# Recurrent attention and two feed-forward blocks on one core: the first chunk rebuilt, and products of both batches at one place

**Trace summary.** How to read it: one execution, slowest core, us unless ns; L and a number is a source line. 1 busy time by engine, 2 the same in 40 slices (tenths; PEclk the granted TensorE clock), 3 DMA queues, 4 the chain that set the end, 5 groups by cost and what they waited for, 6 DMA issues and landing times.

```text
span 589.8 us, 13805 instructions
## 1 busy us (share of the span) xinstructions
PE 555.5 (94%) x5908; PEld 486.9 (83%) x5908; DVE 291.8 (49%) x554; ACT 246.8 (42%) x538; POOL 105.2 (18%) x131
## 2 busy tenths in 40 slices
PE   5678978999999999999999999999999999999997
PEld 4567867888988898898889999888888888888885
DVE  3859848773675378456835477412132121322211
ACT  3264685447526552843375456322232222322222
POOL 4824502262046015402500000000000000000000
PEclk8559999999999999999999999999999999999999
DMA  9124253102110201120000910000001000010001
GB/s 261 57 87 143 82 144 87 34 3 54 39 34 3 66 29 35 28 66 3 2 4 12 409 66 1 1 0 1 0 1 54 1 0 1 0 55 0 1 0 54
DMA packets 10669, 28.35 MB, mean 48 GB/s; under 512 B 1840, under 2 KB 4848, under 8 KB 9840
## 3 DMA queue, kind: packets, MB, share of 16 engines
q1 hardware_dynamic: 10208, 26.88, 14.1%
q10 hardware_dynamic: 400, 0.58, 0.4%
HBM read 24.51 MB, written 2.36 MB: 46 GB/s over the span
## 4 chain that ended last, share of the span: by engine, by line
PE 75%; ACT 10%; DVE 8%; issue 4%; DMA 1%; POOL 1%; ACTq 0%; DVEq 0%
PE v_ps L935 8%; PE g_ps L935 8%; PE v_ps L937 7%; PE g_ps L937 7%; PE g_ps L936 7%; PE v_ps L936 7%; PE o_ps L941 7%; PE o_ps L935 4%; PE o_ps L937 4%; PE o_ps L936 4%; PE o_ps L942 3%; PE a_ps L852 3%; ACT arena L513 3%; ACT arena L521 2%; DVE w_lo L341 2%
## 5 line engine op out<-in xcount | busy, mean ns | idle before, releaser
L792 DVE TENSOR_TENSOR hid<-v_ps,hid 128x256 f32<-128x256 f32 (+1 forms) x108 | 55.4, 513 | 199.7 <-PE v_ps L937 179.6
L629 ACT ACTIVATE h_both<-hid 128x256 fp32r<-128x256 f32 (+1 forms) x108 | 52.7, 488 | 156.0 <-DVE hid L792 155.9
L613 ACT ACTIVATE hid<-g_ps 128x256 f32<-128x256 f32 (+1 forms) x108 | 49.1, 454 | 141.4 <-PE g_ps L937 141.1
L935 PE MATMUL g_ps<-x_hi,w_hi 128*128 128x256 f32 (+1 forms) x324 | 105.7, 326 | 0.9 <-DVE w_lo L341 0.9
L935 PE MATMUL v_ps<-x_hi,w_hi 128*128 128x256 f32 (+1 forms) x324 | 105.2, 325 | 0.4 <-DVE hid L792 0.4
L937 PE MATMUL v_ps<-x_hi,w_lo 128*128 128x256 f32 (+1 forms) x324 | 103.1, 318 | 0.3 <-issue 0.3
L936 PE MATMUL v_ps<-x_lo,w_hi 128*128 128x256 f32 (+1 forms) x324 | 103.0, 318 | 0.0
L936 PE MATMUL g_ps<-x_lo,w_hi 128*128 128x256 f32 (+1 forms) x324 | 103.0, 318 | 0.0
L937 PE MATMUL g_ps<-x_hi,w_lo 128*128 128x256 f32 (+1 forms) x324 | 103.0, 318 | 0.0
L459 POOL TENSOR_TENSOR arena<-arena 112x256 f32<-112x256 f32 x82 | 79.9, 992 | 86.3 <-PE a_ps L852 75.4
L941 PE MATMUL o_ps<-h_both,w_hi 128*128 128x512 f32 x216 | 82.1, 410 | 3.0 <-DVE w_lo L341 2.7
(11 more groups left out here) (72 smaller groups left out, 700.0 us busy)
## 6 DMA issues: line engine op xcount, KB each, us to landing
x<-wts SPq DMA_DIRECT2D x18, 384.0 KB, 5.4
arena<-wts SPq DMA_DIRECT2D x6, 1152.0 KB, 11.0
arena<-w_t SPq DMA_DIRECT2D x6, 448.0 KB, 3.5
arena<-r_t SPq DMA_DIRECT2D x12, 192.0 KB, 3.2
arena<-v_s SPq DMA_DIRECT2D x6, 384.0 KB, 3.1
arena<-k_t SPq DMA_DIRECT2D x5, 448.0 KB, 3.8
out<-x SPq DMA_DIRECT2D x4, 384.0 KB, 3.4
out<-x SPq DMA_DIRECT2D x3, 256.0 KB, 2.2
```

Of the source, the lines that this page charges most:

```text
L613: nc.scalar.activation(hid[:, i % 2, 0:width(n)], g_ps[:, 0:width(n)], ACT.Copy if ITEMS[n][0] else ACT.Silu).then_inc(gated_done, 1)
L629: nc.scalar.activation(h_part(i, h_hi), hid[:, i % 2, 0:width(n)], ACT.Copy)\
L792: nc.vector.tensor_tensor(both, v_ps[:, 0:width(n)], both, ALU.mult).then_inc(hid_done, 1)
L935: nc.tensor.matmul(o, w_hi[w][:, f], hi, start=start, stop=False)
```

**Timings so far.**

- median of 3 runs: 592.18 us
- the profiled execution: 591.63 us, span 589.8 us
- PE busy (TensorE matmuls): 555.5 us, 94% of the span
- DVE (VectorE): 291.8 us, 49%
- ACT (ScalarE): 246.8 us, 42%
- POOL (GpSimd): 105.2 us, 18%
- granted TensorE clock, mean: 0.971
- chain that ended last, by engine: PE 75%, ACT 10%, DVE 8%, issue 4%

**Task.**

```
def _attn_ref(r, k, v, w, u):        # B 2, H 8, S 768, D 48
    for t in range(S):
        cur = einsum('bhd,bhe->bhde', u[None] * kt, vt)
        y[:, :, t] = einsum('bhd,bhde->bhe', rt, state + cur)
        state = wt[:, :, :, None] * state + einsum('bhd,bhe->bhde', kt, vt)

def _moe_ref(x, w_gate, w_val, w_out, rms_g):   # 1536 tokens, 384 -> 1536 -> 384
    xn = x / sqrt(mean(x * x, -1) + 1e-06) * rms_g
    g = xn @ w_gate
    return (g / (1 + exp(-g)) * (xn @ w_val)) @ w_out

def _moe2_ref(x, w_a, w_b, w_out):
    return ((x @ w_a) * (x @ w_b)) @ w_out

x = attention output as (B * S, H * D); result = _moe2_ref(_moe_ref(x))
```

**Patch.** The first chunk gets a plan of slots of its own (`FIRST`, against `STEADY` for the others). Its inputs are ordered anew: w after r, and the weight loads wait for k and w. ScalarE loads its table ahead of the data, and half of the first scaling of k by u is done by VectorE. The first chunk's products with v go to a PSUM bank for each batch, its squares to a buffer for each batch, the squares are taken ahead of the evictions, VectorE evicts, and TensorE sums the squares over four matmuls in place of VectorE's reduction. Six weight steps' high parts are split ahead, not four. In all chunks the k transposes of both batches stand in one slot, and so do the products with v; in the chunks between the first and the last the state products follow them at once. These go to one bank for both batches, and the state update is one pass over both. The numbers of dummy matmuls between levels and after attend, `WARM_LEVEL` and `WARM_TAIL`, are 0.

```diff
-LEVEL_AT = 0
-LEVEL_END = LEVEL_AT + 2 * NL
-R_FLAT_AT = (13, 14)
-DIAG_AT = (12, 14)
-ATTEND_AT = (16, 18)
-K_TOKEN_AT = (17, 19)
-SUM_AT = (18, 21)
-STATE_AT = 25
-FIRST_STATE = 32
-MEAN_AT, MS_AT, NEWTON_AT, NORM_AT = 23, 24, 26, 28
-SPLIT_AT = 29
+STEADY = dict(diag=(9, 11), r_flat=(13, 13), k_token=15, kt_copy=(15, 16), attend=18, evict=(18, 19),
+              sums=(19, 21), s_update=22, mean=22, inverse=23, newton=25, norm=27, split=28)
+FIRST = dict(diag=(9, 13), r_flat=(None, None), k_token=15, kt_copy=(20, 21), attend=16, evict=(17, 18),
+             sums=(18, 19), s_update=33, mean=19, inverse=20, newton=22, norm=24, split=25)
 BONUS_AHEAD = 33
 
-WARM_FIRST, WARM_BETWEEN = 12, 14
+WARM_FIRST, WARM_LEVEL, WARM_TAIL, WARM_BETWEEN = 12, 0, 0, 14
 CONSTS = C + T + NM * T // 2
 STEP_W = 2 * DM
 NSTEPS = 3 * NJ // 2
@@ -110,9 +103,8 @@
 
 ORDER2 = sorted(range(NSTEPS), key=free_step)
 
-EARLY_HI = (6, 7, 8, 9)
-EARLY_LO = (17, 19, 22, 32)
-EARLY = len(EARLY_HI)
+EARLY_HI = (2, 3, 4, 5, 6, 7)
+EARLY_LO = (12, 13, 14, 15)
...
+        def y_bank(q, c):
+
+            return (a_ps[0] if q else o_ps[0]) if c else y_ps
+
+        def squares_of(q, c):
+
+            return first_squares if c and q == 0 else squares
+
+        def mean_bank(q):
+            return (y_ps if q else o_ps[1])[:, 0:N]
...
-                sp.dma_start(ww, w_t[q]).then_inc(w_in, 16)
+                if q:
+                    sp.dma_start(ww, w_t[q]).then_inc(w_in, 16)
...
+                if q == 0:
+                    sp.dma_start(ww, w_t[q]).then_inc(w_in, 16)
...
+            sp.wait_ge(k_in, 16)
+            sp.wait_ge(w_in, 16)
...
+            nc.gpsimd.memset(ones[:], 1.0).then_inc(ones_set, 1)
...
+            def square(q, c):
+
+                act.wait_ge(y_done, chunk_n(q, c))
+                if q and c:
+                    act.wait_ge(sq_summed, chunk_n(q, 0))
+                elif q:
+                    act.wait_ge(sq_summed, chunk_n(q - 1, B - 1))
+                yy = y_bank(q, c)[0:ROWS, :].rearrange("p (g t) -> p g t", g=PAIRS)
+                nc.scalar.activation(squares_of(q, c), yy, ACT.Square).then_inc(squared, 1)
+
+            def evict(q, c):
+
+                act.wait_ge(y_done, chunk_n(q, c))
+                if c == 0:
+                    act.wait_ge(xlo_done, KD * q)
+                t = slice(c * C, (c + 1) * C)
+                yy = y_bank(q, c)[0:ROWS, :].rearrange("p (g t) -> p g t", g=PAIRS)
+                nc.scalar.activation(y3[0:ROWS, t], yy[:, KD, :], ACT.Copy)
+                nc.scalar.activation(xr[0:ROWS, :, t], yy[:, 0:KD, :], ACT.Copy).then_inc(y_copied, 1)
...
-                for p in range(PAIRS):
+                for p in range(PAIRS if q else PAIRS // 2):
...
+            act.dma_start(ucol[:], u_col).then_inc(u_in, 16)
             act.dma_start(kk, k_t[0]).then_inc(k_in, 16)
-            act.dma_start(ucol[:], u_col).then_inc(u_in, 16)
             act.dma_start(consts[:], shape_consts).then_inc(consts_in, 16)
+            act.wait_ge(ones_set, 1)
+            nc.scalar.activation(hid[:, 0, 0:1], ones[:, 0:1], ACT.Abs_reciprocal_sqrt)
...
-            nc.vector.memset(ones[:], 1.0).then_inc(ones_set, 1)
-
             nc.vector.memset(rr[ROWB // 2:ROWB, 0], 0.0).then_inc(zeroed, 1)
             nc.vector.memset(rr[0:ROWB, 1], 0.0).then_inc(zeroed, 1)
             nc.vector.memset(rr[ROWB:ROWS, 0], 0.0).then_inc(zeroed, 1)
+            dve.wait_ge(u_in, 16)
+            dve.wait_ge(k_in, 16)
+            for p in range(PAIRS // 2, PAIRS):
+                last = nc.vector.tensor_scalar(ku[:, p:B * PAIRS:PAIRS, :], kk[:, p:B * PAIRS:PAIRS, :],
+                                               ucol[:, p:p + 1], None, ALU.mult)
+            last.then_inc(ku_first, 1)
             nc.vector.memset(y_ps[:], 0.0).then_inc(zeroed, 1)
+            nc.vector.memset(o_ps[0][:], 0.0).then_inc(zeroed, 1)
...
+            def update_state(q):
+
+                dve.wait_ge(u_done, chunk_n(q, B - 1))
+                dve.wait_ge(y_done, chunk_n(q, B - 1))
+                up = a_ps[1][:, 0:B * PAIRS * D].rearrange("p (g e) -> p g e", g=B * PAIRS)
+                both = st.rearrange("p c g e -> p (c g) e")
+                for rows in HALF:
+                    own = both[rows, :, rows]
+                    tot = block_products(C)[rows].rearrange("p (g o) -> p g o", o=1)\
+                        .broadcast_to([D, B * PAIRS, D])
+                    ins = nc.vector.tensor_tensor(own, own, tot, ALU.mult)
+                link(ins)
+                for rows in HALF:
+                    own = both[rows, :, rows]
+                    last = nc.vector.tensor_tensor(own, own, up[rows], ALU.add)
+                last.then_inc(s_upd, B)
+
+            def first_evict(c):
+
+                dve.wait_ge(squared, chunk_n(0, c))
+                t = slice(c * C, (c + 1) * C)
+                yy = y_bank(0, c)[0:ROWS, :].rearrange("p (g t) -> p g t", g=PAIRS)
+                nc.vector.tensor_copy(y3[0:ROWS, t], yy[:, KD, :])
+                nc.vector.tensor_copy(xr[0:ROWS, :, t], yy[:, 0:KD, :]).then_inc(y_copied, 1)
...
-                        pe.wait_ge(s_upd, chunk_n(q - 1, c))
+                        pe.wait_ge(squared, chunk_n(q - 1, B - 1))
+                        pe.wait_ge(s_upd, chunk_n(q - 1, B - 1))
                     else:
+                        pe.wait_ge(ku_first, 1)
...
             def state_product(q, c):
-                pe.wait_ge(kt_copied, chunk_n(q, c))
+                pe.wait_ge(kt_copied, chunk_n(q, B - 1))
                 for h in range(H):
                     p, half = divmod(h, 2)
                     rows = HALF[half]
-                    last = nc.tensor.matmul(a_ps[c][rows, p * D:(p + 1) * D], ktok[:, c, p, rows],
+                    at = (c * PAIRS + p) * D
+                    last = nc.tensor.matmul(a_ps[1][rows, at:at + D], ktok[:, c, p, rows],
                                             vv[:, c, h * D:(h + 1) * D], start=True, stop=True)
                 last.then_inc(u_done, 1)
...
-                    else:
-                        pe.wait_ge(zeroed, 5)
-                else:
-                    pe.wait_ge(squared, chunk_n(q, c - 1))
+                if q == 0:
+                    pe.wait_ge(zeroed, 5)
+                elif c and q < NQ - 1:
+                    pe.wait_ge(kt_copied, chunk_n(q, 0))
                 for p in range(PAIRS):
-                    o = y_ps[:, p * C:(p + 1) * C]
+                    o = y_bank(q, c)[:, p * C:(p + 1) * C]
...
+            def first_sum(c):
+
+                pe.wait_ge(squared, chunk_n(0, c))
+                for p in range(PAIRS):
+                    ins = nc.tensor.matmul(mean_bank(0)[:, c * C:(c + 1) * C], ones[0:ROWS, :],
+                                           squares_of(0, c)[:, p, :], start=p == 0, stop=p == PAIRS - 1)
+                    if p == PAIRS - 2:
+                        ins.then_inc(sq_summed, 1)
+                    elif p == PAIRS - 1 and c == B - 1:
+                        ins.then_inc(ms_done, 1)
+
             def mean_square(q):
 
                 pe.wait_ge(sq_summed, chunk_n(q, B - 1))
-                pe.wait_ge(squared, chunk_n(q, B - 1))
-                nc.tensor.matmul(y_ps[:, 0:N], ones[0:ROWS, :], square_sum[0:ROWS], start=True, stop=True)\
+                nc.tensor.matmul(mean_bank(q), ones[0:ROWS, :], square_sum[0:ROWS], start=True, stop=True)\
                   .then_inc(ms_done, 1)
 
             def attention(q, k):
-                if LEVEL_AT <= k < LEVEL_END and (k - LEVEL_AT) % B == 0:
+                li = level_at(k)
+                if li is not None:
                     for c in range(B):
-                        level(q, (k - LEVEL_AT) // B, c)
-                c = at_slot(k, K_TOKEN_AT)
-                if c is not None and q < NQ - 1:
-                    k_by_token(q, c)
-                c = at_slot(k, ATTEND_AT)
-                if c is not None:
-                    attend(q, c)
-                if k == STATE_AT and q < NQ - 1:
+                        level(q, li, c)
+                    if q == 0:
+                        keep_warm(WARM_LEVEL)
+                if k == plan(q)["k_token"] and q < NQ - 1:
+                    for c in range(B):
+                        k_by_token(q, c)
+                if k == plan(q)["attend"]:
+                    for c in range(B):
+                        attend(q, c)
+                    if 0 < q < NQ - 1:
+                        for c in range(B):
+                            state_product(q, c)
+                    if q == 0:
+                        keep_warm(WARM_TAIL)
+                if k == plan(q)["mean"] and q:
+                    mean_square(q)
+                if k == plan(q)["mean"] and q == 0:
+                    for c in range(B):
+                        first_sum(c)
                     for c in range(B):
                         state_product(q, c)
-                if k == MEAN_AT:
```

(125 more changed lines are left out.)

**After the run.** About level: a run takes 0.39% less time than it did.

| | before | after |
|---|---|---|
| median, 11 runs each | 592.58 us (591.39 to 594.49) | 590.23 us (588.75 to 591.88) |
| ratio, 95% interval | | 0.9961 (0.995 to 0.9973) |
| profiled execution, span | 591.63 us, 589.8 us | 589.17 us, 587.4 us |
| PE busy | 555.5 us | 553.2 us |
| DVE, ACT, POOL busy | 291.8, 246.8, 105.2 us | 291.5, 244.8, 106.5 us |

The kernel is faster by 2.35 us (0.4%), where 7.5 were forecast; 590.23 lies above the range of 580.8 to 588.6.

What follows compares the result with a forecast made beforehand. The prediction saw the gain mostly at the start, where TensorE has no feed-forward work yet. Its terms, 6.5 - 1.5 + 1 + 1.5, summed to 7.5 us saved: 584.7 us, range 580.8 to 588.6.

Steps and rivals of the forecast that it cites:

- the forecast's terms for the start: First chunk to feed-forward: start about 6.5 us earlier, 1.5 given back in the stretch after it, about 1 saved by merged update.
- The inputs land earlier: 3 us at the levels.: Start: inputs land 1 to 2 us earlier, table load moves into the wait, VectorE halves scaling; 3 of about 4 us counted.
- The seven levels keep their chain.: First chunk's seven levels: their chain stays as it was; no gain or loss counted.
- The end of attention gives 4.0.: First chunk: own banks 1.3, square ahead of copies 0.65, TensorE's sums 1.1, diagonal copy out of the queue about 1.
- 1.3 us counted for banks of their own: End of attention: batch 1's products no longer wait from 33.45 to 34.76 for batch 0's evictions, 1.3 us.
- The repack may hold the norm by 0.5.: End of attention: y is copied after the square, so the DMA repack has less slack and may hold the norm 0.5 us.
- 1.5 us are given back in the stretch after the start, and the merged update saves 1.: After the start: VectorE's weight splits and weights behind the repack cost 1.5 us; merged state update saves VectorE about 1.
- The later chunks give 1.5 us.: Later chunks: the square's own bank removes most of TensorE's 2.5 us wait; bunched products may hold feed-forward work; 1.5 net.
- The strongest way to a slower end: Bunched products hold TensorE 1.5 us in each of five chunks, VectorE's stretch swallows the early start: 594 us; slower 0.03.

**Why the forecast of 7.5 us was wrong.**

The direction was right, the size was not: 2.35 us were measured. By the forecast's own sum the shortfall of some 5 us has three parts, read from one trace of each kernel. The lead at the start of the feed-forward work was 5.1 us, where 6.5 were forecast. From there to the second chunk it fell to 1.7, a loss of 3.4 where 0.5 was charged. The later chunks gave 0.8 where 1.5 were forecast.

The main cause of the outcome is thus that the early start was not kept: with the first chunk rebuilt and the later chunks left as they were, the kernel took 591.52 us, 0.9989 of before (0.9976 to 1.0002), where the forecast's terms for the start come to 6.0 us. The traces show where the changed kernel lost it, but no run gave it back. The second cause is shown by an experiment and is the larger chance that was missed: the change put the later chunks' mean, inverse, Newton steps, norm and split one slot earlier, and chunks 1 to 3 gained nothing. With these alone put back the kernel took 585.27 us, against 590.23 with the change; with all but the mean put back it took 587.86.

- "The inputs land earlier: 3 us at the levels." Missed. The first products did come 5.8 us earlier (6.89 against 12.67), but the last level only 1.4 (26.01 against 27.44). The forecast named the tree of w as the risk and then did not charge for it. w landed no earlier than before (its tree started at 8.59, against 8.05), the tree ended at 12.9, and TensorE waited 5.06 us for GpSimd. Loading w ahead of r was no cure: the tree was ready at 9.4, r held the first products until 9.95, and the second level started at 13.48 against 13.79. Neither of the two orders brought all three inputs early.
- "The seven levels keep their chain." Nearly: the second level started 2.4 us earlier and the last 1.4, so 1.0 was lost on the way, with 0.86 us at 20.54 in which the profile shows nothing waited for. With w ahead of r the second level started 2.7 us earlier than before, and the last only 0.7.
- "The end of attention gives 4.0." A little too large. The lead grew from 1.4 at the last level to 4.7 at the reading of the mean, 3.3 in all. Of the 1.3 us counted for banks of their own TensorE had stood idle for only 0.8, since batch 0's transposes of k filled the rest. All the transposes now stand ahead of the products with v, where they take 2.0 us of TensorE's queue, which the sum did not charge.
- "The repack may hold the norm by 0.5." The wait was the right one, the term too small. The lead of 4.7 us at the mean was 3.2 at the third norm, which waited for the repack until 40.69 us (43.86 before, without a wait): 1.5 us were lost. The repack's six transfers were issued only 2.8 us earlier than before, so the norm behind them could gain little more than that. With the third norm the last split and the state update came late, and TensorE stood 1.7 us ahead of the second chunk's first products.
- "1.5 us are given back in the stretch after the start, and the merged update saves 1." This step failed by the most. The lead went from 5.1 us at the first gate products to 2.4 at VectorE's first product and 1.7 at the second chunk. The 0.7 us lost within the first feed-forward chunk fit a small term; the 2.6 ahead of VectorE's first product do not. They were lost on the path repack, third norm, last split, state update. The merged update did save VectorE 0.7 us (2.3 for both batches, against 3.0). Moving the state update ahead of the third norm took away the 1.7 us of waiting for it, but a wait of 1.6 us ahead of a gate product took its place, the second chunk's first products came no earlier, and the kernel took 590.07 us.
- "The later chunks give 1.5 us." The forecast took TensorE's 2.5 us of waits for the square as gain and did not look at the slots that moved with them. The waits went, and others came: 2.0 us in chunks 1 to 3 for the gate eviction (three times, 0.60 to 0.70 each), and 1.0 for VectorE's sums. Chunks 1 to 3 took 163.67 us before, 163.62 with the change, 160.61 with inverse to split one slot later, and 159.62 with the mean as well. Chunk 4, beside which no state update runs, gained 0.7 with the change and with both variants alike.
- The mechanism in those chunks: in the slot right ahead of a gate eviction ScalarE loaded the root's table (1.28 us), waited 1.38 for VectorE's inverse behind 2.2 us of state update, took the root and loaded Silu's table again (1.28). With the state update out of the way the late eviction was gone, table loads and all, but the update then held the low part of h (4.9 us of waits, 595.71 us). The slot of one piece can't be judged without what stands beside it on both engines. The Trainium skill, in "ScalarE: Activation LUTs", section "What ACT_TABLE_LOAD costs", puts a load at about 1283 ns for every set, and the traces agree with 1.28 us. The same section adds a drain of about 1380 ns to a switch, which no gap of this case shows: behind the second load the gate eviction starts within 0.01 us.
- The strongest way to a slower end was named as TensorE being held by the bunched products, while the stretch through VectorE swallows the early start. The second half came true for 3.4 of 5.1 us. The first did not: the products in one slot cost no wait that the profile shows.

What stays open: moving the mean's slot on top of the inverse's was worth 2.7 us by the ratios, and the traces show 1.0 of it in chunks 1 to 3. The rest lies in the first feed-forward chunk, where one trace of each kernel has a wait of 1.5 against 2.6 us for the sums, and one stretch of half clock less; how it divides between the two was not measured. No run made the repack start or land earlier, so what a shorter path there is worth is argued from the traces alone. Nor was it tried what the first chunk's k transposes cost ahead of its products with v.

**What to carry to other kernels.**

When a wait is removed from a schedule of slots, list every other piece whose slot moved too, and look at what stands next behind it in each engine's queue: a table load, a root that waited for a late inverse and a table load one place ahead of an eviction that TensorE needs cost 3 us over three chunks here, and one place behind it nothing. A lead won ahead of a shared stretch has to be followed landmark by landmark (first products 5.8, last level 1.4, feed-forward start 5.1, its first product 2.4, second chunk 1.7 us), since every later wait for another engine or transfer may take it. Ask of a transfer that gave no wait before how early it can start: here that bounded the lead at 3 us. Of three inputs needed for the first two levels, the two orders tried only chose which was last.

**What the runs showed of the hardware.**

- TensorE's clock comes and goes early in this kernel. In the profiled execution before, it was granted at half (1.2 GHz) from about 10 to 44 us and in full (2.4 GHz) from there on. In the changed one it rose at about 33 us, and fell to half again for 3.4 us, from 91 us on, after 5 us in which TensorE was busy for 2.08. The trace of the kernel with the rebuilt first chunk alone had three such stretches after the start, of 3.4 us each; one followed a wait for the state update that in the changed kernel, with even less work in the same 2 us (0.76 against 1.09), was followed by none.
- These stretches go with the length of the first feed-forward chunk. It took 62.52 us before, with none, and 63.24 with the change, with 3.4 us at half clock. The three longest of the variants, 65.3 (the earlier state update), 65.5 (w ahead of r) and 66.2 us (inverse to split one slot later), had 10.2 us each.
- They also go with the spread of one and the same kernel. With mean to split one slot later, the run at a mean granted clock of 0.982 took 582.81 us and the one at 0.974 took 585.6; with the state update alone moved back, 592.02 us at 0.982 and 597.42 at 0.970. The profiled execution before had 0.971, where 15 of 23 other runs of that kernel had 0.965.
- GpSimd's tree of seven products took 3.47 us before and 3.48 with w ahead of r, when VectorE stood mostly idle, and 4.31 in the changed kernel, where VectorE worked on the first level beside it; its first product alone took 1.56. VectorE's four low-part splits took 5.38 us there (1.35 each) beside GpSimd's next tree, and 0.96 each in the kernel before, when GpSimd stood still (35.6 and 38.9 us). The Trainium skill, in "Trainium Architecture — The Big Picture", section "What this means for kernel authors", says that VectorE and GpSimd share a pair of ports in SBUF, one locking the other out. These durations agree with engines that hold each other up; they do not show a lock.
